# PSUM banks by a table, transfers in the order of their events, and the passage from attention to the first layer reordered

## What was changed

The modulo becomes a table in which a bank comes back after 2 to 4 tiles (tile 0 of either head: after 3). The sums' transfer goes to the front of each slot's list, then q and k, then v. In the last two heads, centring moves from the first of them into the last; scaling and the split of the first weights move forward in the last. The last head's second product with v and its copy move ahead of the layer, and its normalisation from step 1 to step 0 of the layer.

```diff
+BANK = (0, 1, 2, 0, 1, 2, 1, 0, 1, 2)
...
-            return (up[0], up[1], ps_pt[:])[(QT * p + i) % 3]
+            return (up[0], up[1], ps_pt[:])[BANK[QT * p + i]]
...
-            return 3 if n >= 3 else n + 2 * QT - next(x for x in range(2 * QT - 1, -1, -1) if x % 3 == n % 3)
+            return next(k for k in range(1, 2 * QT + 1) if BANK[n - k] == BANK[n])
...
+                if exists(u + 2):
+                    load_sums(u + 2, p)
+                if exists(u + 3):
+                    load_qk(u + 3, 1 - p)
                 if exists(u + 1):
                     load_v(u + 1)
-                if exists(u + 3):
-                    load_qk(u + 3, 1 - p)
-                if exists(u + 2):
-                    load_sums(u + 2, p)
...
+            pe.wait_ge(biased_done, QT * HEADS)
             transpose_input(0, 0, acc)
             times_values(*LAST_HEAD, 0)
+            times_values(*LAST_HEAD, 1)
...
                 if g == 0:
-                    times_values(*LAST_HEAD, 1)
-                if g == 1:
                     transpose_out(*LAST_HEAD)
...
                 exponential(m, p, 4)
+                if final:
+                    weights_high(0)
+                    scale_input(0, 0, 0)
                 if not first:
                     out_copy(*before(m, p), 1)
                 probs_high(m, p, 2)
                 if final:
-                    weights_high(0)
+                    scale_input(0, 0, 1)
...
                 probs_high(m, p, 3)
-                if final:
-                    for t in range(2):
-                        scale_input(0, 0, t)
...
+            out_copy(*LAST_HEAD, 0)
             z_high(0, 0, acc)
-            out_copy(*LAST_HEAD, 0)
+            out_copy(*LAST_HEAD, 1)
...
                 bias_and_max(m, p, 4)
+                if final:
+                    centre(0, 0)
                 probs_low(m, p, 1)
                 if not more and not final:
                     dve.wait_ge(gain_loaded, 16)
-                    normalise(0, 0)
+                    moments(0, 0)
+                if final:
+                    weights_low(0)
...
                 probs_low(m, p, 2)
-                if final:
-                    weights_low(0)
...
-                if g == 1:
+                if g == 0:
                     invert_sums(*LAST_HEAD)
                     out_scale(*LAST_HEAD)
```

More of the change, by code:

```diff
@@ L1022, in _ @@
                     weights_high(g + 1, 1)
-                if g == 0:
-                    out_copy(*LAST_HEAD, 1)
                 prepare(g, True)
@@ L1103, in head_alone, with moments @@
                 probs_low(m, p, 4)
-            def normalise(n, half):
+            def moments(n, half):
                 i = inputs_before(n, half)
@@ L1118, in normalise, with centre @@
                 nc.vector.tensor_scalar(var_eps[:], mean_var[:, :, 1], 1.0e-6, None, ALU.add).then_inc(eps_done, 1)
+            def centre(n, half):
+                dve.wait_ge(aggr_done, inputs_before(n, half) + 1)
                 for t in range(2):
@@ L1222, in prepare @@
                     if late and n < LB and i in (1, 4):
-                        normalise(n, i // 4)
+                        moments(n, i // 4)
+                        centre(n, i // 4)
                     if not late and n >= LB and (i == 3 or i == 5 and NT[n] == 4):
```

## The program it belongs to

```python
scores = scale * np.matmul(q, k.transpose(0, 1, 3, 2))
cum = np.cumsum(np.maximum(s, 0.0), axis=-1)
bias = -(cum[:, :, :, None] - cum[:, :, None, :])
scores = np.where(causal, -1000000000.0, scores + np.minimum(bias, 0.0))
attn = np.exp(scores - np.max(scores, axis=-1, keepdims=True))
attn = attn / (np.sum(attn, axis=-1, keepdims=True) + 1e-09)
x = np.matmul(attn, v)                      # heads side by side: 2304 x 512
mu = np.mean(x, axis=-1, keepdims=True)
var = np.mean((x - mu) ** 2, axis=-1, keepdims=True)
xn = (x - mu) / np.sqrt(var + 1e-06) * g_ln
x = x + np.maximum(xn @ w_ch1, 0.0) @ w_ch2            # layer one
h = x.transpose(0, 2, 1) @ U @ V
u = x + h.transpose(0, 2, 1)
return u + np.maximum(u @ w_ch1, 0.0) @ w_ch2          # layer two
```

## Baseline

| | before |
|---|---|
| median of 3 runs | 1116.61 us (1112.95 to 1117.73) |
| the profiled execution | 1116.53 us, span 1114.8 us |
| busy share of the span | PE 95%, PEld 83%, DVE 66%, ACT 45%, POOL 40% |
| 100 to 200 us (inside attention) | PE 89.87 us busy, DVE 61.34, ACT 63.84, POOL 72.41; granted clock 0.91 |
| 200 to 300 us (attention, then the passage) | PE 87.27 us busy, DVE 60.90, ACT 59.26, POOL 58.92; granted clock 0.86 |
| 400 to 600 us (layers) | PE 198.99 us busy; granted clock 1.00 |

### Profiler output for the unedited kernel

How to read it: one execution, slowest core, us unless ns; L and a number is a source line. 1 busy time by engine, 2 the same in 40 slices (tenths; PEclk the granted TensorE clock), 3 DMA queues, 4 the chain that set the end, 5 groups by cost and what they waited for, 6 DMA issues and landing times.

```text
span 1114.8 us, 19776 instructions
## 1 busy us (share of the span) xinstructions
PE 1061.1 (95%) x6776; PEld 922.8 (83%) x6776; DVE 733.5 (66%) x1513; ACT 497.3 (45%) x977; POOL 450.1 (40%) x473
## 2 busy tenths in 40 slices
PE   6889889898897999999999999999999999999998
PEld 4667667676787898889888889888988888888887
DVE  5565666557558768867867857976865856766532
ACT  4566666566444344444444434543423432433321
POOL 7677676677116423333424232333232423332100
PEclk9889898889898999999999999999999999999999
DMA  7654454545241321322231343432142233223141
GB/s 227 209 156 127 127 153 132 139 127 168 80 142 57 114 77 57 114 76 76 76 114 57 104 161 101 160 108 87 57 138 97 69 98 115 82 87 114 57 126 45
DMA packets 117861, 122.90 MB, mean 110 GB/s; under 512 B 44001, under 2 KB 84961, under 8 KB 117793
## 3 DMA queue, kind: packets, MB, share of 16 engines
q1 hardware_dynamic: 117792, 121.99, 35.2%
HBM read 103.01 MB, written 18.95 MB: 109 GB/s over the span
## 4 chain that ended last, share of the span: by engine, by line
PE 87%; DVE 3%; issue 3%; DMA 3%; SPq 1%; ACT 1%; POOL 1%; DVEq 0%; POOLq 0%; ACTq 0%
PE ps_up L707 10%; PE ps_up L708 9%; PE ps_up L709 9%; PE ps_acc L754 6%; PE ps_acc L753 6%; PE ps_acc L755 6%; PE ps_s L754 5%; PE ps_s L753 5%; PE ps_s L755 5%; PE ps_s L612 3%; DMA cum_b<-cum_dram 3%; PE ps_up L623 3%; PE ps_x L644 2%; PE ps_x L645 2%; PE ps_x L646 2%
## 5 line engine op out<-in xcount | busy, mean ns | idle before, releaser
L707 PE MATMUL ps_up<-z,w 128*128 128x256 f32 x896 | 255.8, 285 | 4.8 <-DVE z L1160 3.8
L709 PE MATMUL ps_up<-z,w 128*128 128x256 f32 x896 | 254.5, 284 | 0.0
L708 PE MATMUL ps_up<-z,w 128*128 128x256 f32 x896 | 254.5, 284 | 0.0
L547 POOL TENSOR_TENSOR w_f<-raw 128x256 f32<-128x256 f32 x64 | 69.0, 1079 | 409.0 <-DMA raw<-in_moe_w_ch 401.2
L707 PEld LDWEIGHTS ps_up<-z,w 128*128 128x128 f32 x896 | 172.3, 192 | 11.0 <-DVE z L1160 4.2
L708 PEld LDWEIGHTS ps_up<-z,w 128*128 128x128 f32 x896 | 172.5, 193 | 5.0
L709 PEld LDWEIGHTS ps_up<-z,w 128*128 128x128 f32 x896 | 172.8, 193 | 0.0
L753 PE MATMUL ps_acc<-w_hi,h 128*128 128x512 f32 x320 | 126.9, 397 | 1.9 <-DVE x_res L1186 1.9
L754 PE MATMUL ps_acc<-w_lo,h 128*128 128x512 f32 x320 | 126.8, 396 | 0.0
L755 PE MATMUL ps_acc<-w_hi,h 128*128 128x512 f32 x320 | 126.2, 394 | 0.0
L864 ACT ACTIVATE prob<-prob,neg_max 128x128 f32<-128x128 f32 (+4 forms) x160 | 96.1, 603 | 52.0 <-DVE neg_max L1059 47.6
(11 more groups left out here) (162 smaller groups left out, 2547.6 us busy)
## 6 DMA issues: line engine op xcount, KB each, us to landing
raw<-in_moe_w_ch SPq DMA_DIRECT2D x80, 512.0 KB, 3.6
qk_raw<-in_q SPq DMA_DIRECT2D x32, 288.0 KB, 2.8
qk_raw<-in_k SPq DMA_DIRECT2D x32, 288.0 KB, 3.1
cum_b<-cum_dram SPq DMA_DIRECT2D x32, 288.0 KB, 4.1
x_in<-x_dram SPq DMA_DIRECT2D x18, 512.0 KB, 4.5
u_dram<-x_in SPq DMA_DIRECT2D x9, 512.0 KB, 2.8
v_raw<-in_v SPq DMA_DIRECT2D x32, 128.0 KB, 2.2
w_f<-in_moe_w_ch SPq DMA_DIRECT2D x4, 1024.0 KB, 9.3
```

Source lines behind the costliest of these rows:

```text
L547: pool.tensor_tensor(to[:, I5, 1], a21, a22, ALU.add).then_inc(s1_done, 1)
L707: nc.tensor.matmul(bank, w_hi, z_hi, start=(start and c == 0), stop=False, skip_group_check=True)
L708: nc.tensor.matmul(bank, w_hi, z_lo, start=False, stop=False, skip_group_check=True)
L709: last = nc.tensor.matmul(bank, w_lo, z_hi, start=False, stop=(stop and c == 1), skip_group_check=True)
```

## Timing with the edit

Change in run time: -5.0%.

| | before | after |
|---|---|---|
| median | 1117.17 us (4 runs, 1112.95 to 1119.17) | 1061.11 us (4 runs, 1060.33 to 1061.76) |
| ratio | | 0.9503, 95% interval 0.9474 to 0.9531 |
| span of the profiled execution | 1114.8 us | 1058.5 us |
| PE, share of the span | 95% | 97% |
| 100 to 200 us | PE 89.87 us, clock 0.91 | PE 100.00 us, clock 1.00 |

A forecast was written before the change was run, and what follows sets the result against it. The prediction took TensorE to bound attention, standing still once in every pair of heads. From 1116.6 us it took 48 us for the pairs and 4 us for the passage, giving 1064.6 us; it forecast 1064 us, between 1054 and 1083 us.

The forecast's parts named there:

- the two waits inside attention: Attention, even head: TensorE's 1.43 us wait with no event named and one for late sums; both should go, clock staying up.
- the passage: From attention's last head into the layer: moving centring, scaling and the product with v should save about 4 us.
- the wait as the bank: Attention, even head: tile 0 waits 1.43 us for the bank that tile 4 of the head before has only just filled.
- the pair: Two heads' slots in attention: 14.0 us in place of 17.2 us, saving 48 us over some 15 pairs.
- GpSimd as the next bound: In attention, GpSimd needs about 12.5 us of a pair, so the pair was taken at 14.0 us, not 13.6 us.
- strongest way to a slower end: Attention: packed slots make GpSimd's q, k and v splits late; 0.3 us a head, about 1126 us; slower by over 0.5%: 0.01.
- the waits of 1.42, 1.97 and 1.86 us: TensorE's waits in the passage before scores, transposes and the first product; most should go, about 4 us.

## Looking back

### Why the prediction was right

The forecast was 1064 us; 1061.11 us was measured. The direction and the two waits inside attention came out as read; the gain there was taken somewhat too low, and in the passage the size was right for a reason that was mostly not the one given.

**The main cause.** TensorE stood still for 1.43 us in every pair of heads, because tile 0 of an even head used the PSUM bank that the tile just before it had filled, and VectorE, held up by the late sums, freed that bank late. It stood still for about 0.4 us more just ahead of it, because the sums came late; and behind the two it ran at half its clock for 2.7 us. The change takes away all three, and a pair of heads falls from 17.2 to 13.46 us with the clock at 1.00. With the table of banks and the new order of transfers, and the passage as it was, the kernel took 1065.25 us against 1116.35 us: 51.1 us of the whole. The passage's reordering brings it to 1061.11 us, 4.1 us more.

**Bank or sums: both, and they overlap.** The prediction read the wait as the bank and named the late sums as what made VectorE late. Both hold, and they are links of one chain: VectorE stood still for 2.10 us until the sums for the new head's first tile had landed, wrote the low part of the last tile before it only behind that, and TensorE went on 0.11 us after this write. Take away the shared bank and the wait is gone, though the sums are late; take away the lateness and 0.56 of the 1.43 us stay. With the banks' table alone the kernel took 1078.42 us, with the new order of transfers alone 1077.53 us. Savings of 37.9 and 38.8 us add to 76.7 us, yet both together save 51.1 us. Either one alone shortens the standstill enough for the clock to stay at 1.00, and so the clock's share, about 21 us, is gained by either and can be gained once; that accounts for most of the 25.6 us of overlap. What each part alone leaves is about 1 us a pair: with the transfers alone, a bank wait of 0.56 us remains and makes the slot 1.0 us longer; with the table alone, short waits for VectorE and the sums' 4 us transfer on the chain remain, 1.2 us in the pair looked at.

**A term that was mis-sized: the pair.** The prediction took 14.0 us a pair, fearing GpSimd as the next bound, and so 48 us in all. The pair came to 13.46 us, TensorE busy for all of it; GpSimd was busy for 92.44 us of 100 and TensorE had no wait at all in the steady part. The loop and its surroundings gave about 51 us. Busy time of GpSimd per pair, 12.4 us, stayed below TensorE's 13.46 us. The prediction's strongest way to a slower end, GpSimd's splits coming late in every slot, didn't occur, not even with q and k behind v in the queue (1064.02 us with table and sums alone).

**The passage: the size right, the reason mostly not.** The prediction took the waits of 1.42, 1.97 and 1.86 us as what would go, about 4 us; 4.1 us came on top of the other two parts. But waits of 0.68, 0.90 and 0.49 us took their place, and one of 2.37 us before the layer's second step, where 0.35 us had been. From the last head's scores of tile 2, with the wait ahead of them, to the second step's first product, the kernel without the passage part took 22.39 us and the whole change 18.28 us. TensorE's standing still fell by only 1.3 us of these 4.1 us, from 5.79 to 4.54 us. The other 2.9 us are busy time, 16.60 us at a granted clock of 0.77 against 13.74 us at 1.00; the layer's first step alone took 5.48 us at 0.57 and then 2.96 us at 1.00. So the size came out right by luck: the waits that the prediction counted, less those that took their place, gave about a third of it, and it put nothing down for the clock in the passage.

The wait of 2.37 us is the price of one of the moves. Before, the last head's second product with v ran from 295.45 to 297.99 us, between the layer's first and second step, and covered the split of the second step's weights, which ended at 298.28 us. Moved ahead of the layer, it covers nothing: the split still begins behind the first step's last results (on ScalarE at 240.06 us, where the first step ends at 239.59 us), and TensorE waits for it. The wait was 2.37 us in both kernels with the move, and 0.35 and 0.54 us in the two without it.

The passage's reordering alone gave 1.6 us by the medians (1114.8 against 1116.35 us, interval 0.1 to 3.8 us), but 3.4 us in the same stretch of the profiled executions (23.00 against 19.58 us), with the clock at 0.90 and not at 1.00, and with a wait of 1.95 us before the transposes of the output of the head before the last. Whether it gives less alone than with the other parts stays open.

### What to carry to other kernels

List, for every tile that rotates through buffers, how many tiles later its buffer comes back, across the turn of the loop too: a modulo that doesn't divide the loop's length can hide a short distance at the seam (1 here, with 10 tiles and 3 banks), which showed here only as a wait with no event named ("issue"). The engine that frees the buffer took its work in program order, so whatever held it up, here a late transfer, lengthened that wait. In a queue with waits, put the transfer whose event comes first in front, above all the one that the next consumer needs earliest; only that one paid here. Look at the granted clock behind each standstill of TensorE: a short wait may cost more than its length, two repairs that both lift the clock don't add up, and filling the wait with spare matmuls tells how much of the loss is the clock. Before work is moved out of a place, look at what it covers there: the product with v hid the split of the next weights, and 2.37 us of waiting stood there once it was moved.

### What the runs showed of the hardware

- Behind standstills of 0.39 and 1.43 us, 1.3 us of matmuls apart, the granted clock read 0.50 for 2.7 us; behind one of 0.56 us by itself it stayed at 1.00.
- Adding 8 matmuls in the place of a wait to 15 of the 32 heads made the kernel 21.4 us faster (1094.38 against 1115.76 us).
- A wait of 0.56 us for a bank, at full clock, lengthened the slot by 1.0 us.
